# A three-stage fp32 pipeline on one core: the first feed-forward part in twelve tiles of 500 tokens, its down projection by seven block products

### What does this kernel compute?

```python
X = np.fft.rfft(x, axis=1)                       # x: 2 x 3008 x 256
y = np.fft.irfft(X * (filt_r + 1j * filt_i), n=3008, axis=1).reshape(6016, 256)
xn = y / np.sqrt(np.mean(y * y, -1, keepdims=True) + 1e-6) * rms_g
g = xn @ w_gate                                  # 256 -> 1536
z = (g / (1 + np.exp(-g)) * (xn @ w_val)) @ w_out     # 1536 -> 256
r = np.maximum(z @ w_in2, 0)                     # 256 -> 2048
out = (s * r * r + b) @ w_out2                   # 2048 -> 256
```

### What does the change do?

The first part now goes over 12 tiles of 500 tokens (two of 508), in 72 steps of one pair of chunks. Gate and value of the pair are computed for the next step (24 products of 500 columns), then the down projection of this step by seven block products, each in three parts with 250 columns. The sums of the right side use one set of buffers (`right[1]`, `rt_hi[1]`, `rt_lo[1]`). The sums of the down weights are made by GpSimd at the start of the part. A tile's down products stay in banks 4 to 7 and VectorE draws the tile's result out of them during the first step of the next tile. Gate and value take three banks in turn, step 4 has bank 3. The normalisation of the first tile comes behind the filter stage's last products; before, it was done inside it. The first part is written out without a loop. The up weights of the second part too are split by GpSimd, go to DRAM as high and low part and are fetched in the last tile of the first part. In the second part, the three matmuls per tile that began two halves of a bank at once with a block of zeros (500 columns) become matmuls of one half (250 columns).

```diff
-TILE = 376
-TILES = TOKENS // TILE
-LAG1 = 2
-
-LONG2, HALF2 = {0: 254, 11: 254}, 250
+ZTILE = 376
+ZTILES = TOKENS // ZTILE
+
+LONG2, HALF2 = {10: 254, 11: 254}, 250
 MAX2 = max(LONG2.values())
 TILES2 = 12
+PAIRS1 = C1 // 2
+STEPS1 = TILES2 * PAIRS1
 PAIRS2 = C2 // 2
 BLOCKS2 = 7
 REC2 = BLOCKS2 * P
-PREP_AT = 5
+GV = 8 * P
+IN2 = 4 * P
...
+S4_AT = {10: (0, 0), 11: (1, 0), 12: (0, 1), 13: (1, 1)}
+S4_ORDER = tuple(S4_AT.values())
 PRODUCTS2 = ((A11B, B11B, 4, 0), (S2B, T2B, 4, 256), (A12B, B21B, 6, 0), (S4B, B22B, 6, 256),
              (S3B, T3B, 5, 0), (S1B, T1B, 5, 256), (A22B, T4B, 7, 0))
 FREED2 = (1, 1, 3, 3, 6, 6, 7)
-PIECE2 = HALVES * FF2 // TILES
+ZBANK = 3
+
+Z_IN = {0: (3,), 1: (4, 5), 2: (6,), 3: (7,), 4: (8, 9), 5: (10,), 6: (11,), 7: (12, 13), 8: (14,), 9: (15,)}
+UNITS = tuple((kind, i) for i in range(PAIRS2) for kind in ("in", "out"))
+UNIT_AT = {(1 + i // 2, 1 + 3 * (i % 2)): i for i in range(len(UNITS))}
...
-            def gate_val(t, par, c):
-
-                q = t * C1 + c
-                if c == 0:
+            def gate_val(n, e):
+
+                t, p = divmod(n, PAIRS1)
+                q = 2 * n + e
+                if p == 0 and e == 0:
                     pe.wait_ge(xl_done, t + 1)
-                if is0(t) and c % 3 == 0:
-                    pe.wait_ge(w1_lo, min(6 + 4 * (c // 3), PIECES1))
-                if not (isinstance(q, int) and q < 2):
-                    pe.wait_ge(hmul_done, q - 1)
-                for w, (hi, lo, done) in enumerate(((gate_hi, gate_lo, gate_mm), (val_hi, val_lo, val_mm))):
+                if t == 0 and e == 0:
+                    if p < 2:
+                        pe.wait_ge(w1_lo, 2 * p + 2)
+                    else:
+                        pe.wait_ge(w1_lo_dve, 2 * p - 2)
+                for w, done in enumerate((gate_mm, val_mm)):
+                    i = 2 * q + w
+                    if i >= 3:
+                        pe.wait_ge((silu_done, hmul_done)[(i - 3) % 2], (i - 3) // 2 + 1)
                     for k in range(HALVES):
-                        mm = split_product(bank[2 * (c % 2) + w][:, 0:TILE], hi[:, k, c * P:(c + 1) * P],
-                                           lo[:, k, c * P:(c + 1) * P], xn_hi[:, par, k], xn_lo[:, par, k],
+                        mm = split_product(bank[i % 3][:, 0:2 * half2(t)], gv_hi[p][:, w, e, k], gv_lo[p][:, w, e, k],
+                                           xn_hi[t % 2][:, k, 0:2 * half2(t)], xn_lo[t % 2][:, k, 0:2 * half2(t)],
                                            k == 0, k == HALVES - 1)
                     mm.then_inc(done, 1)
 
-            def down(t, par, c):
-                q = t * C1 + c
-                pe.wait_ge(hl_done, q + 1)
-                if is0(t):
-                    pe.wait_ge(w1d_lo, -(-(c + 1) * DIM // PIECE1))
-                if c == 0 and not (isinstance(t, int) and t == 0):
-                    pe.wait_ge(y1_act, t)
-                    pe.wait_ge(y1_dve, t)
-                for k in range(HALVES):
-                    mm = split_product(bank[4 + k][:, 0:TILE], down_hi[:, c * DIM + k * P:c * DIM + (k + 1) * P],
-                                       down_lo[:, c * DIM + k * P:c * DIM + (k + 1) * P], h_hi[:, c % 4], h_lo[:, c % 4],
-                                       c == 0, c == C1 - 1)
-                mm.then_inc(down_mm, 1)
+            def down(n):
+
+                t, p = divmod(n, PAIRS1)
+                pe.wait_ge(dl_done, n + 1)
+                if t == 0:
+                    pe.wait_ge(down_done, p + 1)
+                    if p == 0:
+                        pe.wait_ge(p_done, 6 * ALL)
+                        pe.wait_ge(w_done, 2 * ALL)
+                        pe.wait_ge(y_done, 4)
+                h = half2(t)
+                for (left, rt, b, col), freed in zip(PRODUCTS2, FREED2):
+                    if p == 0 and t:
+                        pe.wait_ge(drawn1, BLOCKS2 * (t - 1) + freed)
+                    acc = bank[b][:, col:col + h]
+                    hi, lo, xh, xl = down_both[p][:, 1, left], down_both[p][:, 0, left], rt_hi[1][:, rt, 0:h], rt_lo[1][:, rt, 0:h]
+                    nc.tensor.matmul(acc, hi, xh, start=(p == 0 and col == 0), stop=False)
+                    nc.tensor.matmul(acc, hi, xl, start=False, stop=False)
...
             step2(ALL - 1)
-            step4(1, 1, 1)
-            gate_val(0, 0, 0)
+            gate_val(0, 0)
             step3(ALL - 2, 0)
             pe.wait_ge(p_done, 6 * (ALL - 1))
-            gate_val(0, 0, 1)
+            gate_val(0, 1)
             step3(ALL - 2, 1)
+            step4(2, 0, ZBANK)
...
+            for n in range(STEPS1):
+                t, p = divmod(n, PAIRS1)
+                if n + 1 < STEPS1:
+                    gate_val(n + 1, 0)
+                    if n == 0:
                         step3(ALL - 1, 0)
-                    down(t, par, c)
-                    if is0(t) and c == 0:
+                    gate_val(n + 1, 1)
+                    if n == 0:
                         step3(ALL - 1, 1)
-                    if c in (5, 7) and not near_end(t):
-                        step4(t + 2, par, (c - 5) // 2)
-                    if last and c in (5, 7):
-                        bias_sum((c - 5) // 2)
-
-            first_pairs(pe, body1)
+                        step4(2, 1, ZBANK)
+                else:
+                    hidden(0, 0, 0)
+                    hidden(0, 0, 1)
+                zs = Z_IN.get(t, ())
+                at_p = p - (1 if t == 0 else 0)
+                if 0 <= at_p < 2 * len(zs):
+                    step4(zs[at_p // 2], at_p % 2, ZBANK)
+                if t == TILES2 - 2 and p in (1, 3):
+                    bias_sum((p - 1) // 2)
+                down(n)
...
                 for (left, rt, b, col), freed in zip(PRODUCTS2, FREED2):
-                    if p == 0 and not is0(t):
+                    if p == 0 and is0(t):
+                        pe.wait_ge(drawn1, BLOCKS2 * (TILES2 - 1) + freed)
+                    elif p == 0:
                         pe.wait_ge(drawn, BLOCKS2 * (t - 1) + freed)
                     acc = bank[b][:, col:col + h]
-                    hi, lo, xh, xl = out2_hi[p][:, left], out2_lo[p][:, left], rt_hi[p % 2][:, rt, 0:h], rt_lo[p % 2][:, rt, 0:h]
-                    if p == 0 and b != 7 and col == 0:
-                        both = bank[b][:].rearrange("p (i c) -> p i c", i=2)[:, :, 0:h]
-                        nc.tensor.matmul(both, hi, rt_hi[0][:, rt::BLOCKS2 - rt, 0:h], start=True, stop=False)
-                    else:
-                        nc.tensor.matmul(acc, hi, xh, start=(p == 0 and b == 7), stop=False)
+                    hi, lo, xh, xl = out2_both[p][:, 1, left], out2_both[p][:, 0, left], rt_hi[p % 2][:, rt, 0:h], rt_lo[p % 2][:, rt, 0:h]
...
+            def down_high(n, part):
+                h = half2(n // PAIRS1)
+                a0, a1 = ((0, 3), (3, BLOCKS2))[part]
+                if part:
+                    a.wait_ge(dmix3_done, n + 1)
                 else:
-                    a.wait_ge(s3_mm, 2 * ALL - 2 + 2 * (q // 2))
-                nc.scalar.copy(h_hi[:, c % 4], h[:, c % 2]).then_inc(hh_done, 1)
-
-            def first_root():
-                a.wait_ge(sum_mm, 1)
-                a.wait_ge(consts_in, 16)
-                nc.scalar.activation(rms[:, 0:TILE], bank[7][:, 0:TILE], ACT.Sqrt, bias=eps, scale=1.0 / DIM).then_inc(sqrt_done, 1)
+                    a.wait_ge(hmul_done, 2 * n + 2)
+                if n:
+                    a.wait_ge(down_mm, BLOCKS2 * n)
+                nc.scalar.copy(rt_hi[1][:, a0:a1, 0:h], right[1][:, a0 + 1:a1 + 1, 0:h]).then_inc((dh1_done, dh2_done)[part], 1)
+
+            def first_y(t):
+
+                f, h = first2(t), half2(t)
+                _, _, b, col = PRODUCTS2[0]
+                a.wait_ge(down_mm, BLOCKS2 * (PAIRS1 * t + PAIRS1 - 1) + 2)
+                nc.scalar.copy(y[:, 0, f + h:f + 2 * h], bank[b][:, col:col + h]).then_inc(y1_out, 1)
 
...
+            def hmul(n, e):
+                q, h = 2 * n + e, half2(n // PAIRS1)
                 dve.wait_ge(silu_done, q + 1)
                 dve.wait_ge(val_mm, q + 1)
-                if not is0(q, 1):
-                    dve.wait_ge(hl_done, q - 1)
-                nc.vector.tensor_tensor(h[:, c % 2], bank[2 * (c % 2) + 1][:, 0:TILE], act[:, c % 2],
-                                        ALU.mult).then_inc(hmul_done, 1)
-
-            def low(t, c):
-                q = t * C1 + c
-                dve.wait_ge(hh_done, q + 1)
-                if is0(q, 3):
-                    dve.wait_ge(spec_done, 2 * ALL - 1 + q // 2)
-                nc.vector.tensor_tensor(h_lo[:, c % 4], h[:, c % 2], h_hi[:, c % 4].bitcast(F32),
-                                        ALU.subtract).then_inc(hl_done, 1)
+                if n and e == 0:
+                    dve.wait_ge(dl_done, n)
+                nc.vector.tensor_tensor(right[1][:, 2 * e:2 * e + 2, 0:h],
```

(228 more changed lines are left out.)

618 lines of the change are left out of this document (224 added, 394 removed).

### What does the profiler show before the change?

One profiled execution on the slowest core, in us unless ns is written; L12 is line 12 of the kernel. 1 busy time (PEld: TensorE's weight loads), 2 busy tenths in 40 slices (PEclk: granted clock), 3 DMA queues, 4 the chain that ended last, 5 costly groups with the idle time before them and its releaser, 6 DMA issues.

```text
span 1220.5 us, 21081 instructions
## 1 busy us (share of the span) xinstructions
PE 1209.4 (99%) x7338; PEld 1133.0 (93%) x7338; DVE 744.5 (61%) x1235; ACT 704.3 (58%) x1288; POOL 182.9 (15%) x202
## 2 busy tenths in 40 slices
PE   8999999999999999999999999999999999999997
PEld 5679999999999999999999999999999999999997
DVE  4677444444445444544444357777787778787776
ACT  2366434443444434443344367887787788778776
POOL 6565111103312333123110000000000000000000
PEclk9999999999999999999999999999999999999999
DMA  9764000000110111102000060000000000000000
GB/s 280 249 213 165 14 13 15 13 0 21 52 52 2 50 52 52 43 9 82 0 0 1 1 240 3 18 18 18 1 17 17 0 17 17 17 0 17 18 18 18
DMA packets 25983, 55.84 MB, mean 46 GB/s; under 512 B 2256, under 2 KB 17744, under 8 KB 25040
## 3 DMA queue, kind: packets, MB, share of 16 engines
q1 hardware_dynamic: 25936, 55.24, 13.3%
HBM read 35.44 MB, written 19.79 MB: 45 GB/s over the span
## 4 chain that ended last, share of the span: by engine, by line
PE 91%; POOL 3%; issue 3%; DVE 1%; DMA 1%; ACT 1%; SPq 0%; DVEq 0%; POOLq 0%; ACTq 0%
PE bank L480 23%; PE bank L479 23%; PE bank L481 23%; PE bank L620 6%; PE bank L621 6%; PE bank L619 6%; PE bank L469 2%; POOL spec L1146 2%; DMA f<-filt 1%; POOL f L1139 1%; PE bank L617 1%; PE bank L458 0%; PE bank L448 0%; ACT right L783 0%; DVE right L1013 0%
## 5 line engine op out<-in xcount | busy, mean ns | idle before, releaser
L979 DVE TENSOR_TENSOR h<-bank,act 128x376 f32<-128x376 f32 x192 | 105.3, 549 | 294.8 <-PE bank L481 275.7
L677 ACT ACTIVATE act<-bank 128x376 f32<-128x376 f32 x192 | 93.1, 485 | 330.2 <-PE bank L481 329.9
L797 ACT CAST rt_hi<-right 128x750 fp32r<-128x750 f32 (+1 forms) x192 | 177.5, 931 | 81.1 <-DVE right L1020 49.5
L1028 DVE TENSOR_TENSOR rt_lo<-right,rt_hi 128x750 fp32r<-128x750 f32 (+1 forms) x192 | 204.6, 1071 | 25.5 <-ACT rt_hi L797 21.7
L620 PE MATMUL bank<-rt_lo,out_both 128*128 128x250 f32 (+1 forms) x588 | 164.7, 280 | 0.0
L621 PE MATMUL bank<-rt_hi,out_both 128*128 128x250 f32 (+1 forms) x588 | 163.9, 279 | 0.0
L619 PE MATMUL bank<-rt_hi,out_both 128*128 128x250 f32 (+1 forms) x552 | 154.4, 280 | 0.0
L480 PE MATMUL bank<-xn_lo,in_hi 128*128 128x500 f32 (+1 forms) x384 | 149.8, 390 | 0.0
L481 PE MATMUL bank<-xn_hi,in_lo 128*128 128x500 f32 (+1 forms) x384 | 149.4, 389 | 0.0
L479 PE MATMUL bank<-xn_hi,in_hi 128*128 128x500 f32 (+1 forms) x384 | 149.2, 388 | 0.0
L479 PE MATMUL bank<-xn_hi,gate_hi 128*128 128x376 f32 x384 | 131.3, 342 | 0.0
(11 more groups left out here) (116 smaller groups left out, 2339.5 us busy)
## 6 DMA issues: line engine op xcount, KB each, us to landing
out_both<-wrec SPq DMA_DIRECT2D x7, 896.0 KB, 6.4
x_ring<-x SPq DMA_DIRECT2D x16, 384.0 KB, 5.4
f<-filt SPq DMA_DIRECT2D x8, 768.0 KB, 11.0
by_j<-w_b SPq DMA_DIRECT2D x4, 1536.0 KB, 6.1
z_ring<-by_j SPq DMA_DIRECT2D x32, 192.0 KB, 2.8
out<-staged SPq DMA_DIRECT2D x20, 250.0 KB, 2.0
wrec<-prep_lo SPq DMA_DIRECT2D x8, 448.0 KB, 3.4
wrec<-prep_hi SPq DMA_DIRECT2D x8, 448.0 KB, 3.9
```

Source lines behind the costliest of these rows:

```text
L677: nc.scalar.activation(act[:, c % 2], bank[2 * (c % 2)][:, 0:TILE], ACT.Silu).then_inc(silu_done, 1)
L797: nc.scalar.copy(rt_hi[p % 2][:, a0:a1, 0:h], right[p % 2][:, a0 + 1:a1 + 1, 0:h]).then_inc((rh1_done, rh2_done)[part], 1)
L979: nc.vector.tensor_tensor(h[:, c % 2], bank[2 * (c % 2) + 1][:, 0:TILE], act[:, c % 2], ALU.mult).then_inc(hmul_done, 1)
L1028: op = nc.vector.tensor_tensor(rt_lo[p % 2][:, a0:a1, 0:h], right[p % 2][:, a0 + 1:a1 + 1, 0:h], rt_hi[p % 2][:, a0:a1, 0:h].bitcast(F32), ...
```

### How fast was the old version?

| | |
|---|---|
| time, median of 3 | 1223.59 us (1221.84 to 1223.72) |
| the profiled execution: its own time, its span | 1222.48 us, 1220.5 us |
| TensorE matmul busy | 1209.4 us (99%), 7338 instructions |
| VectorE busy | 744.5 us (61%) |
| ScalarE busy | 704.3 us (58%) |
| GpSimd busy | 182.9 us (15%) |
| mean granted TensorE clock | 0.998 |
| chain that ended last | TensorE 91%, GpSimd 3%, issue 3% |

### Did it help?

Run time went up by 1.4%.

The changed kernel takes 1239.04 us (1238.23 to 1240.45) beside 1223.32 for the kernel before: ratio 1.0137, 95% interval 1.0122 to 1.0152, slower by 1.4%.

A forecast was written before the change was run, and what follows sets the result against it. TensorE, 99% busy, was taken to bound both parts. Its terms, -25 - 4 + 14 + 6 + 2 = -7 us, gave about 1216 us, likely between 1204 and 1228, with a chance of 0.75 for faster.

The forecast's parts named there:

- TensorE's own work: First part: matmuls in new tiles take 569 us for twelve and 1 for the longer tiles, against 595: 25 us less.
- Second part: Second part: 36 halved zero-block matmuls save 0.11 us each, 4 us in all.
- change of parts: Between first and second part: about 2 us more, for the draws before the first projection.
- Tile changes: First part, 11 tile changes: casts, copy, draws and low parts outlast TensorE's products; waits of 1 to 2 us each, 14 us.
- Start: Start of first part: first tile's normalisation behind the filter's last products, TensorE idle; 6 us with the later down weights.
- Inside a tile: First part, within tiles: two casts and low parts fit under 24 gate and value matmuls, 5.4 us; no cost in the sum.
- The way to a slower end: First part: late down-weight preparation and loads cost 10 us, late VectorE 3 us per tile change: 1237 us; slower, chance 0.16.

### Why was the prediction wrong: right on TensorE's work and the tile changes, blind to a slowed VectorE?

The forecast was 1216 us, 7 us less than before; the kernel took 1239.04, 15.7 us more. Two terms of the forecast's sum failed: the start of the first part, put at 6 us, cost about 19, and the inside of a tile, where casts and low parts were said to fit under TensorE's 24 gate and value products and so to cost nothing, cost about 12. Behind both stands one step that was not taken: VectorE's durations came from a stage in which GpSimd rests, and with GpSimd working they are up to twice as long and more. The largest single cost, the draws at the tile changes (14.8 us), had been forecast.

1. *TensorE's own work, 25 us less in the first part: right.* Where nothing waits, a step of 24 matmuls of 500 columns and 21 of 250 took 7.87 to 7.97 us against 7.9 forecast. By the measured spacings (0.172 us for 376 columns, 0.227 for 500, 0.117 for 250) the matmuls of the whole part make 24 to 25 us less, against 25.
2. *Second part, 4 us less, and change of parts, 2 more: right within a microsecond.* Together they became 1.1 us shorter.
3. *Tile changes, 14 us: right in mechanism and size.* The forecast was that the draws would hold up the low parts by 1 to 2 us at every change of tile. At each of 11 changes VectorE drew the last tile's result in seven sums (2.8 us) before it made the low parts that TensorE waited for. With only that order turned round, low parts first, the kernel took 1223.09 us, 14.8 us less than the changed kernel, 0.16% over the kernel before. This is the largest single cause of the measured loss: without it the change would be worth nothing, with it 1.4% are lost.
4. *Start, 6 us: the first mis-sized term.* The first gate product came 6.9 us later (5.4 to 5.8 in most of the other profiled executions; 5.5 had been worked out for the normalisation). But during 9.8 us of idle time the granted clock fell to 1.2 GHz, which held for 11 matmuls (2.3 us), and the first tile lost about 10 us more. Of these 5.9 went when GpSimd's preparation of the down weights was left out, with clears in its place. The prediction had asked only whether those weights come in time, and not what GpSimd's work does to VectorE meanwhile. Together about 19 us in place of 6.
5. *Inside a tile, nothing: the second mis-sized term.* The prediction took VectorE's durations from the second part, where GpSimd rests (0.94 and 1.20 us for the low parts), and found everything to fit. In the first part GpSimd works, and VectorE's instructions with two inputs from SBUF took twice as long beside it: 2.45 in place of 1.20 us in the mean of 12 low parts, 3.12 at most. With the chain normalise, cast, SiLU in order behind a late VectorE, and three banks for gate and value, TensorE waited about 12 us in tiles 1 to 11 beside the tile changes (this is the remainder: late start, half clock and all excess of steps over their matmuls make 44 us, less 19 at the start and 13 at the changes; 7.8 us of idle time and about 2 us at half clock can be pointed to in the trace). Leaving out GpSimd's preparation for the second part gave back 6.5 us. It left GpSimd's squares for each normalisation in place, and under them two sums still took 1.95 and 1.36 us in place of 0.42, so GpSimd's share may be larger than 6.5. The kernel before did much of this work on GpSimd too, and its trace had the sign: low parts of 376 elements took 0.88 us beside a busy GpSimd, 0.54 otherwise. There TensorE never had to wait for them, with VectorE busy for 45% of a stretch of the first part and two chunks between a hidden product and its use; after the change VectorE is busy for near 80% and one set of buffers is left. Which of the two differences counts more wasn't tried.

The sum in the traces: -25 - 1 + 19 + 13 + 12 = +18 us (the span grew by 18.2), against -25 - 2 + 6 + 14 + 0 = -7. The way to a slower end that the prediction named (late down weights, a late VectorE at tile changes) came close to the time, 1237 us, yet mostly by luck, for its mechanism was another: TensorE never waited for those weights in the trace, and it was the preparing that cost. With the order of the draws turned round and GpSimd's preparation of all down weights and of the second part's up weights replaced by clears, the kernel took 1214.49 us, 0.5% under the kernel before, and still waited 9.6 us for the first normalisation and 8.3 us for SiLUs. So 23.1 us lie in those three causes, more than the loss. The order on ScalarE, the three banks and the loading of ScalarE's tables (1.28 us, twice a tile) were not separated. What the first tile's remaining late steps come from (the splitting of the gate and value weights stands in order on ScalarE and VectorE there) wasn't tried by itself.

### What carries over to other kernels?

When work moves onto an engine, take its durations from a stretch where its neighbours are as busy as they will be: a group's duration from a stage with an idle GpSimd says nothing about a stage with a working one. When a product form with fewer matmuls needs a longer chain between two uses of one buffer, list that chain in the order in which the engines will run it, and put what TensorE waits for ahead of what only has to be done some time; here that order alone was worth 14.8 of the 16.8 us lost. And look for the slow instructions in the kernel before: they may be there already and cost nothing, until a shorter chain of buffers makes something wait for them.

### What did the hardware show beyond that?

GpSimd clears, which only write SBUF, in place of GpSimd sums left VectorE's low parts of 1000 elements at 1.24 us on average (1.50 in the changed kernel). The three of them behind the first tile that overlapped such a clear, by 0.07 to 0.32 us, took 1.19 us, as with GpSimd idle. TensorE's clock also fell to half inside the first part of the changed kernel: the last gate and value products before a down projection stood 0.42 us apart from 417.75 us on, after a wait of 2.24 us:

```profile
418.00:420.00 2.00, 2.00 (x6) 1.58 (x7) 1.87 (x3) 0.17 (x1) 0.00 (x0) 0.50 0.03 8
```

After a wait of 2.86 us, which ended at 152.78 us, six matmuls still went at full clock, and it fell at 154.65; that step took 9.55 us, and 7.87 in the run without GpSimd's preparation of the down weights, where the clock did not fall. With the first SiLU of a pair put ahead of ScalarE's second cast, the waits for low parts grew to 35.1 us in 21 pieces of at most 2.7, and the clock fell eight times. Waits of this length can thus cost more than their sum.
